# Attention units in pairs: seven TensorE visits of two units each in the first layer

## The diff under test

Units 10 to 23 are mixed in pairs (e, e + 1), at steps 2 and 10 of a block, where each unit had a visit of its own at -2, 2, 6 and 10. A visit of a pair reads the state and adds the scores of both units, then scores the next two units, then renews both states. y of even units goes to banks 6 and 7, and the scores of even units to the second halves of these banks. A second place for the scaled k and two more for the scaled r are added: the k in what was the second place of the relu, the r in the room that k and r of units from 8 on leave in `rkv`, as their rows are 48 words and no longer 64. The relu writes to one place from the second block on.

```diff
+    PAIRED = 10
+    SHORT = 2 * 3 * DM + HP - D
...
-    place(2, [(-8, -7, -7), (-5, -4, -3), 1, 4], [], [-2, 2, 6, 10], [5, 6, 12, 12])
+    place(2, [(-8, -7, -7), (-5, -4, -3), 0, 1], [], [-2, 2, 10, 10], [5, 6, 12, 12])
     for m in range(3, BLOCKS):
-        place(m, [-8, -4, 0, 4], [], [-2, 2, 6, 10], [5, 6, 12, 12])
+        place(m, [-9, -7, -1, 1], [], [2, 2, 10, 10], [5, 6, 12, 12])
...
+        kT_pair = g_raw[:, 1, :].rearrange("p (g t) -> p g t", g=PAIRS)
+        kT_of = lambda e: kT_odd if e < UNITS and e % 2 else kT_pair if e >= PAIRED and e % 2 else kT[:, :, :]
+        rT_more = [rkv[:, i, SHORT:SHORT + BT].rearrange("p (g t) -> p g t", g=PAIRS) for i in range(2)]
+        rT_of = lambda e: rT_more[e % 2] if e >= PAIRED and e % 4 >= 2 else rT[:, e % 2, :, :]
...
+        def score_at(e):
+
+            return PAIRS * T if e >= PAIRED and e % 2 == 0 else 0
...
         def y_banks(e):
 
-            return banks_of(e - 2 if 2 <= e < UNITS else e)
+            return (6, 7) if e >= PAIRED and e % 2 == 0 else banks_of(e - 2 if 2 <= e < UNITS else e)
 
         def state_place(e):
 
+            if e >= PAIRED:
+                return (0, 1), (1 - e % 2) * PAIRS * T
...
+        def g_place(n, f):
+
+            return g_raw[:, f % 2 if n == 0 else 0, :]
...
-            for e in range(UNITS, ALL):
+            for e in range(PAIRED, ALL, 2):
+                for i in range(2):
+                    k_times_u(e + i)
+                    times_r(e + i)
+                for i in range(2):
+                    set_diagonal(e + i)
+                if e > PAIRED:
+                    decay(e - 1)
                 if e < LEAVING:
                     tail(e)
+                    tail(e + 1)
                     decay(e)
...
+            def state_products(e):
                 for g in range(PAIRS):
                     for q, i in QUARTERS:
                         rows, cols = slice(q * HP, q * HP + D), slice(i * T, (i + 1) * T)
                         last = nc.tensor.matmul(y(e, g, q, i, D), state[rows, e % 2 * 2 + i, g, :],
+                                                rT_of(e)[rows, g, cols], start=(g == 0), stop=False,
                                                 skip_group_check=True)
                 last.then_inc(state_read, 1)
...
+            def mix_pair(e, s):
+
+                half_loaded(pe, v_loaded, e)
+                if e + 2 < ALL:
+                    pe.wait_ge(k_scaled, e + 4)
+                    pe.wait_ge(r_scaled, e + 4)
+
+                pe.wait_ge(masked, e + 2)
+                pe.wait_ge(g_lo_done, s + 2)
+                pe.wait_ge(y_made, e)
+                pe.wait_ge(state_made, kept(e))
+                state_products(e)
+                mix_scores(e)
+                state_products(e + 1)
+                mix_scores(e + 1)
+                if e + 2 < ALL:
+
+                    pe.wait_ge(y_made, e + 1)
+                    score(e + 2)
+                    score(e + 3)
+
+                    pe.wait_ge(y_made, e + 2)
                     renew_state(e)
+                    renew_state(e + 1)
...
-                if in_bank(s - 2):
+                if n > 0:
+                    act.wait_ge(g_done, s)
+                elif in_bank(s - 2):
                     after(act, g_done, s - 1)
...
+                    if s in beside[MIX_PAIR] and beside[MIX_PAIR][s] < LEAVING:
+                        e = beside[MIX_PAIR][s]
+                        mask(e + 2)
+                        mask(e + 3)
+                        keep_state(e)
...
                     if ahead:
                         square_lo(*ahead)
+                    if s in beside[MIX_PAIR] and beside[MIX_PAIR][s] < LEAVING:
+                        keep_state(beside[MIX_PAIR][s] + 1)
```

More of the change, by code:

```diff
@@ L77, in attention_ffn_kernel @@
     X2_ROOM = -(-PRODUCTS_AT // (2 * W1))
+    assert PAIRED == FLIPPED + 2 and RKV - SHORT >= BT
     assert LATE_SIZE >= 4 * FACTOR_HALF + 2 * DM and PRODUCTS_AT + N2 * HALVES * BT + OUT_AT + OUT_SLOTS * 2 * DM <= N1 * 2 * W1
     assert ROUNDS == 2 * (N2 // 2) and KT == 3
-    TURN, LATER, FLIP, FLIP_K, FLIP_R, SUM, SCORE, MIX, SPLIT = range(9)
-    beside = [{} for _ in range(9)]
+    TURN, LATER, FLIP, FLIP_K, FLIP_R, SUM, SCORE, MIX, SPLIT, MIX_PAIR = range(10)
+    beside = [{} for _ in range(10)]
     def place(m, turns, later, mixes, splits):
@@ L98, in place @@
             assert mixes[i] % 2 == 0
-            beside[MIX][start + mixes[i]] = e
+            if e < PAIRED:
+                beside[MIX][start + mixes[i]] = e
+            elif e % 2 == 0:
+                assert mixes[i + 1] == mixes[i]
+                beside[MIX_PAIR][start + mixes[i]] = e
             beside[SPLIT].setdefault(start + splits[i], []).append(e)
@@ L175, in attention_ffn_kernel @@
         half = lambda e: rkv[:, e // 2 % 2, :]
-        rk_of_half = lambda e, x: half(e)[:, 2 * x * RK:2 * (x + 1) * RK].rearrange("p (h d) -> p h d", d=HP)
+        rk_of_half = lambda e, x: half(e)[:, 2 * x * RK:2 * (x + 1) * RK].rearrange("p (h d) -> p h d", d=HP) \
+            if e < FLIPPED else half(e)[:, 2 * x * DM:2 * (x + 1) * DM].rearrange("p (h d) -> p h d", d=D)
         flat_rk = lambda e, x: half(e)[:, (2 * x + e % 2) * RK:(2 * x + e % 2 + 1) * RK]
-        rk_heads = lambda e, x: flat_rk(e, x).rearrange("p (h d) -> p h d", d=HP)[:, :, 0:D]
+        rk_heads = lambda e, x: flat_rk(e, x).rearrange("p (h d) -> p h d", d=HP)[:, :, 0:D] if e < FLIPPED else \
+            half(e)[:, (2 * x + e % 2) * DM:(2 * x + e % 2 + 1) * DM].rearrange("p (h d) -> p h d", d=D)
+        v_at = lambda e: 4 * RK if e < FLIPPED else 4 * DM
         blocks_at = lambda e: X2 + KT * BT - 4 * BT if e // 2 * 2 == FLIPPED else e // 2 % 2 * 4 * BT
@@ L184, in attention_ffn_kernel @@
         blocks_of = lambda e, x: blocks_of_half(e, x)[:, e % 2 * BT:(e % 2 + 1) * BT]
-        v_of_half = lambda e: half(e)[:, 4 * RK:4 * RK + 2 * DM].rearrange("p (h d) -> p h d", d=D)
-        v_flat = lambda e: half(e)[:, 4 * RK + e % 2 * DM:4 * RK + (e % 2 + 1) * DM + HP - D]
+        v_of_half = lambda e: half(e)[:, v_at(e):v_at(e) + 2 * DM].rearrange("p (h d) -> p h d", d=D)
+        v_flat = lambda e: half(e)[:, v_at(e) + e % 2 * DM:v_at(e) + (e % 2 + 1) * DM + HP - D]
         g_flat = g_raw[:, :, :].rearrange("p a t -> p (a t)")
@@ L194, in attention_ffn_kernel @@
         kT_odd = x2_flat[:, 2 * BT:3 * BT].rearrange("p (g t) -> p g t", g=PAIRS)
-        kT_of = lambda e: kT_odd if e < UNITS and e % 2 else kT[:, :, :]
+        kT_pair = g_raw[:, 1, :].rearrange("p (g t) -> p g t", g=PAIRS)
+        kT_of = lambda e: kT_odd if e < UNITS and e % 2 else kT_pair if e >= PAIRED and e % 2 else kT[:, :, :]
+        rT_more = [rkv[:, i, SHORT:SHORT + BT].rearrange("p (g t) -> p g t", g=PAIRS) for i in range(2)]
+        rT_of = lambda e: rT_more[e % 2] if e >= PAIRED and e % 4 >= 2 else rT[:, e % 2, :, :]
         scores_of = lambda e: in_places(g_flat[:, (e - 2) * BT:(e - 1) * BT]) if 2 <= e < UNITS else \
@@ L329, in squared, with scored_by @@
         def squared(n, f):
-            return hid[f % 2][:, :] if in_bank(n * N1 + f) else g_raw[:, f % 2, :]
+            return hid[f % 2][:, :] if in_bank(n * N1 + f) else g_place(n, f)
+        def g_place(n, f):
+            return g_raw[:, f % 2 if n == 0 else 0, :]
+        def scored_by(e):
+            return e // 2 * 2 + 2 if e >= PAIRED else e + 1
         def cols_of(e):
@@ L673, in _ @@
             decay(3)
-            for e in range(UNITS, ALL):
+            for e in range(UNITS, PAIRED):
                 k_times_u(e)
                 times_r(e)
+                tail(e)
+                set_diagonal(e)
+                decay(e)
+            for e in range(PAIRED, ALL, 2):
[6 more added lines that the diff above has]
+                    decay(e - 1)
                 if e < LEAVING:
                     tail(e)
-                set_diagonal(e)
-                if e < LEAVING:
+                    tail(e + 1)
                     decay(e)
@@ L748, in score @@
                         rows, cols = slice(q * HP, q * HP + D), slice(i * T, (i + 1) * T)
-                        to = bank[score_banks(e)[q]][cols, g * T:(g + 1) * T]
-                        last = nc.tensor.matmul(to, kT_of(e)[rows, g, cols], rT[rows, e % 2, g, cols],
+                        to = bank[score_banks(e)[q]][cols, score_at(e) + g * T:score_at(e) + (g + 1) * T]
+                        last = nc.tensor.matmul(to, kT_of(e)[rows, g, cols], rT_of(e)[rows, g, cols],
                                                 start=True, stop=True)
@@ L756, in y @@
                 return bank[y_banks(e)[i]][row:row + n, g * T:(g + 1) * T]
+            def state_products(e):
+                for g in range(PAIRS):
+                    for q, i in QUARTERS:
+                        rows, cols = slice(q * HP, q * HP + D), slice(i * T, (i + 1) * T)
+                        last = nc.tensor.matmul(y(e, g, q, i, D), state[rows, e % 2 * 2 + i, g, :],
```

(82 more changed lines are left out.)

## The program it belongs to

```python
for t in range(S):
    cur = np.einsum('bhd,bhe->bhde', u[None] * kt, vt)
    y[:, :, t] = np.einsum('bhd,bhde->bhe', rt, state + cur)
    state = w[None, :, :, None] * state + np.einsum('bhd,bhe->bhde', kt, vt)
...
h = x @ w_in             # x is y, 3072 x 384; w_in 384 x 2048
g = np.maximum(h, 0.0) ** 2
x = g @ w_out            # 2048 x 384
...
out = ((x @ w_a) * (x @ w_b)) @ w2_out   # 384 x 1536, 1536 x 384
```

## Baseline

| what | value |
|---|---|
| median of 3 runs | 890.32 us (889.55 to 891.01) |
| the profiled execution: its time, its span | 890.83 us, 889.1 us |
| TensorE busy, share of the span | 880.8 us, 99% |
| VectorE, ScalarE, GpSimd busy | 545.6, 364.2, 270.5 us |
| chain that ended last | TensorE 96%, VectorE 1%, GpSimd 1% |
| granted TensorE clock | 1.00 of full speed |

### Profiler output for the unedited kernel

The page is one execution under the profiler, slowest core; times in us unless marked ns, Lnnn a source line. Parts: engine busy times, 40 slices in busy tenths (PEclk is TensorE's granted clock), DMA queues, the critical chain, the costliest instruction groups (busy, mean ns, idle before and its releaser), DMA issues.

```text
span 889.1 us, 16971 instructions
## 1 busy us (share of the span) xinstructions
PE 880.8 (99%) x6848; PEld 754.1 (85%) x6848; DVE 545.6 (61%) x748; ACT 364.2 (41%) x593; POOL 270.5 (30%) x304
## 2 busy tenths in 40 slices
PE   8999999999999999999999999999999999999998
PEld 7788888888888888888888888998888999888998
DVE  8678656555555555433645687764778765677532
ACT  4534333333233333334434554344454344455332
POOL 7356322223222231020003444342253332342041
PEclk9999999999999999999999999999999999999999
DMA  9987536635355241023005121125122023120013
GB/s 153 183 147 145 95 48 126 95 69 94 53 82 104 29 72 55 1 72 124 1 1 178 54 71 45 36 63 178 54 72 63 19 65 105 54 71 22 14 46 81
DMA packets 184028, 67.57 MB, mean 76 GB/s; under 512 B 148493, under 2 KB 182414, under 8 KB 183950
## 3 DMA queue, kind: packets, MB, share of 16 engines
q1 hardware_dynamic: 176496, 61.18, 31.2%
q10 hardware_dynamic: 7454, 5.31, 2.5%
HBM read 52.69 MB, written 9.44 MB: 70 GB/s over the span
## 4 chain that ended last, share of the span: by engine, by line
PE 96%; DVE 1%; POOL 1%; issue 1%; ACT 0%; ACTq 0%; DMA 0%; DVEq 0%; POOLq 0%
PE banks L856 21%; PE banks L988 10%; PE banks L986 10%; PE banks L987 10%; PE banks L883 8%; PE banks L884 7%; PE banks L887 7%; PE banks L1034 6%; PE banks L1040 6%; PE banks L1035 6%; PE banks L774 1%; PE banks L750 1%; PE banks L787 1%; PE banks L720 1%; PE banks L797 1%
## 5 line engine op out<-in xcount | busy, mean ns | idle before, releaser
L856 PE MATMUL banks<-xT,weights 128*128 128x512 f32 x864 | 211.7, 390 | 0.8 <-DVE weights L412 0.8
L856 PEld LDWEIGHTS banks<-xT,weights 128*128 128x128 f32 x864 | 161.8, 188 | 34.8 <-DVE weights L412 1.3
L1574 DVE TENSOR_TENSOR partial<-banks,partial 128x512 f32<-128x512 f32 x144 | 98.5, 690 | 77.7 <-PE banks L988 77.3
L1239 ACT ACTIVATE partial<-banks 128x512 f32<-128x512 f32 x144 | 86.2, 599 | 132.7 <-PE banks L988 129.0
L1436 DVE TENSOR_TENSOR g_lo<-banks,g_hi 128x512 fp32r<-128x512 f32 x94 | 65.0, 692 | 115.1 <-ACT g_hi L1100 115.0
L1100 ACT ACTIVATE g_hi<-banks 128x512 fp32r<-128x512 f32 x94 | 56.4, 600 | 147.6 <-PE banks L887 108.3
L883 PE MATMUL banks<-g_hi,weights 128*128 128x512 f32 x288 | 114.8, 399 | 0.0
L884 PE MATMUL banks<-g_hi,weights 128*128 128x512 f32 x288 | 112.2, 390 | 0.0
L986 PE MATMUL banks<-x_parts,factor_slots 128*128 128x512 f32 x264 | 102.7, 389 | 0.0
L988 PE MATMUL banks<-x_parts,factor_slots 128*128 128x512 f32 x264 | 102.7, 389 | 0.0
L987 PE MATMUL banks<-x_parts,factor_slots 128*128 128x512 f32 x264 | 102.7, 389 | 0.0
(11 more groups left out here) (146 smaller groups left out, 1461.4 us busy)
## 6 DMA issues: line engine op xcount, KB each, us to landing
stage<-in_moe_w_a SPq DMA_DIRECT2D x18, 384.0 KB, 3.3
stage<-in_moe_w_b SPq DMA_DIRECT2D x18, 384.0 KB, 3.2
out_raws<-in_moe_w_out SPq DMA_DIRECT2D x36, 192.0 KB, 2.4
rkv<-in_v SPq DMA_DIRECT2D x24, 192.0 KB, 4.4
x_dram<-stage SPq DMA_DIRECT2D x6, 768.0 KB, 3.5
xT<-x_dram SPq DMA_DIRECT2D x6, 768.0 KB, 5.9
xT<-y_pad SPq DMA_DIRECT2D x22, 144.0 KB, 2.8
stage<-in_moe_w_out ACTq DMA_DIRECT2D x13, 192.0 KB, 3.8
```

The source lines that it names most:

```text
L856: return nc.tensor.matmul(hid[f % 2][:, :], w_part(kt), xT[:, q, x_part, kt, :], start=start, stop=stop)
L1239: nc.scalar.activation(partial[:, q % 2, to, :], round_banks[q % 2][at][:, :], ACT.Copy)\
L1574: nc.vector.tensor_tensor(part, round_banks[q % 2][at][:, :], part, ALU.add).then_inc(summed, 1)
```

## On the chip

The edit cost 2.4% of the run time.

The changed kernel took 911.05 us (median of 6 runs, 908.86 to 915.33) against 889.53 us for the kernel before on the same chip: ratio 1.0242, 95% interval 1.0227 to 1.0256, 21.5 us slower. The forecast was 893.2 us, at most 895.0. The profiled execution was the longest of the six, 915.33 us; its span is 24.5 us longer than that of before (913.6 against 889.1).

A forecast was written before the change was run, and what follows sets the result against it. TensorE was taken to bound the kernel, with 96% of the chain that ended last; -1.5 + 3.8 + 0.6 + 0.8 - 0.6 = about +3 us gave 893.2 us, range 890.9 to 895.0.

The forecast's parts named there:

- follow each other without idle time: Premise where the change acts: TensorE's products run without gaps, so only TensorE time or a new wait moves the end.
- The number of products stays, and seven visits of fourteen go: -1.5 us.: TensorE's visits: same products, seven fewer times going in and out at about 0.22 us each, -1.5 us.
- Step 18, with flips in both steps before it, should wait some 0.6 us.: TensorE at step 18: waits some 0.6 us because of earlier flips, part of +0.8 us for moved flips.
- 0.29 us each, 13 new ones: Pair visits: mix_scores(e) waits for state_products(e) with no score between to hide it, 13 new waits of 0.29 us, +3.8 us.
- There is no slack: Step just before a visit: flips move there, g_lo ends about with the up products; with step 18's wait, +0.8 us.
- The renewal now waits until ScalarE has taken the second y.: State renewal in pair visits: second y taken about 0.1 us late in six visits, +0.6 us.
- The last pair, -0.6 us: Last pair of units: no longer pays twice for scattered waits, perhaps -0.6 us.

## Afterwards

### Why the prediction was wrong

The sign was right and the size was off by seven times: +3 us was forecast, +21.5 measured. The main cause of the outcome was not in the sum at all: **TensorE runs out of instructions in the pair visits.** With the slow products behind the gaps, that is 12.0 of the 24.5 us in the profiled run. The step that failed is the premise that TensorE's products "follow each other without idle time" in a pair visit as they did in single ones. The second cause, the flips of units 10 and 11 one and three steps earlier, was in the sum, far too small: 0.6 us against 7.8.

**1. "The number of products stays, and seven visits of fourteen go: -1.5 us."** Here the sets of a pair were taken at the price of a single visit's. I counted products and entries, and not how many instructions come in a row. A product is a weight load and a matmul, and a pair visit has 8 sets of 64 such instructions, 512, where a single visit had 256. TensorE's 2 x 6848 instructions come in 54 packets, 254 to a packet, waits not counted. The seven gaps of the pair visits lie 758, 762, 758, 762, 252 and 758 TensorE instructions behind one another, counted in the trace: three packets' worth, or one. So they come where one packet's instructions end, whichever product stands there. What happens shows in the longest gap. TensorE, then the DMA share in 40 slices from 366.0 to 369.3 with the instruction queue (packets, MB, share of 16 engines):

```profile
366.78 0.66 PE L837 MATMUL banks<-rkv,k_tail 64*48 64x48 f32 x41
369.25 0.48 PE L837 MATMUL banks<-rkv,k_tail 64*48 64x48 f32 x23 [1.81 <-issue]
```

```profile
DMA  0000000900000000000000000578899736323036
...
q8 instruction: 1, 0.02, 2.5%
```

One instruction packet starts in the eighth slice, at about 366.6; 2.5% of 16 x 3.3 us is 1.3 us, so it lands at about 367.9, and the products go on at 369.25, 1.3 us later. No semaphore stands between product 41 and product 42. Small products use an instruction in about 7 ns (0.47 us for 64), so a packet's worth is gone in 1.9 us; a packet of 1.3 us that can be used 1.3 us after it landed takes 2.6. In a run of 512 what is at hand was mostly not enough; runs of 256 did not go dry in this layer's steps of the kernel before, and one of the six did, by 0.6 to 0.7 us, in each kernel with the pair visits cut. The Trainium skill, "Advanced Engine Details and Errata", ISA Cache, states a line of 16 KB, 256 instructions, and only two such lines; packets of 254 instructions and pair visits that go dry 256 to 508 instructions after their start agree with it. It also gives TensorE 128 KB, which eight lines would fill; with that much at hand such runs should not go dry, and the runs speak against it.

Two runs show it as the cause. With the pair visits cut in three by big products the kernel took 905.5 us, not 911.05, although the cuts themselves cost 3.8 us, and one gap was left where there were seven. And the kernel before, with its single visits merely lengthened to 512 instructions by repeated scoring, had gaps in six of the seven: 915.55 us in a single run, where the added products account for 903.

**2. After some of the long gaps TensorE ran at half clock.** Granted clock (third figure from the end) in stretches of the changed kernel: the scoring and the rest of step 18, what followed the gap above, and the step after it:

```profile
128.71:135.69 6.98, 6.98 (x138) 6.17 (x138) 2.47 (x4) 0.60 (x1) 3.80 (x4) 0.54 0.35 43
...
369.25:372.84 3.59, 3.59 (x33) 2.87 (x34) 0.56 (x1) 0.00 (x0) 0.83 (x1) 0.70 0.26 61
372.84:377.56 4.72, 4.72 (x20) 3.81 (x18) 1.86 (x3) 1.20 (x2) 0.00 (x0) 0.87 0.03 8
```

0.54 is nearly all at 1.2 GHz instead of 2.4; a set of small products took 0.86 us there instead of 0.47. TensorE had stood still for 1.45 and 2.44 us before the first of these, for 1.81 us before the second. A gap of 1.84 us at step 58 was followed by such a stretch too (0.72 from 328.33 to 331.50). So a wait on the bounding engine can cost more than its length: the gap of 1.81 us came with a step 2.95 us longer than one without gaps (12.01 against 9.06) and 0.64 us more in the next.

**3. "Step 18, with flips in both steps before it, should wait some 0.6 us."** This is the term that was mis-sized: steps 17 and 18 took 7.8 us more (4.2 us of late starts, 2.9 us of slow products at half clock behind them, 0.5 us for the scoring of unit 11 that moved there), and with the flips and this scoring alone put back the kernel took 904.09 us, 7.0 us less. I had seen that two flips follow each other, but not that the first needs a block whose loading had been issued just before (the chain goes from the issuing queue through that transfer to the flip), that VectorE, which took its work in order here, held back the squares and low parts of the up products behind them, and that the wait would be followed by half the clock. How much the block and how much the two flips in a row have of it was not tried apart; the trace has 1.98 us of waiting for the block.

**4. "0.29 us each, 13 new ones", the wait for the state products.** Right: state to scores took 0.74 and 0.72 us in a pair, 0.25 to 0.27 us over a set of 0.47.

**5. "There is no slack" for g_lo, the low parts that VectorE makes, at the start of a visit.** Right in kind, but the sum had 0.2 us for it (0.8 less the 0.6 of step 18), and six pair visits that begin 0.33 us late make 2.0. g_lo itself was no later than in the kernel before: at one of these visits it ended at 205.18, the up products at 205.22.

```profile
204.49 0.69 DVE L1519 TENSOR_TENSOR g_lo<-banks,g_hi 128x512 fp32r<-128x512 f32 x1 [0.21 <-ACT g_hi L1172]
```

But a pair waits for g_lo ahead of its state products, where a single visit waited behind them; and from g_lo's release TensorE's queue went through three wait instructions, from 205.22 to 205.49, before the first weight load at 205.52. That these could not pass earlier because g_lo's stands first is likely, not tried apart; the last pair, with no flips in the step before it, began without the 0.33 us.

**6. "The renewal now waits until ScalarE has taken the second y."** Not seen: in the changed kernel's visits the renewals followed the scoring at once (in one, sets at 365.85, 366.32 and 366.78; ScalarE's copy of the second y had ended at 366.70).

**7. The last pair, -0.6 us, since it "no longer pays twice for scattered waits":** -0.55 us measured, but that the numbers agree is luck. The last two units had five sets of small products in the kernel before and have four now, as the scoring of unit 23 stands in the pair ahead (and that of unit 11 at step 18), and a set costs 0.47 us; the waits gave back some 0.1. So the pairs without gaps cost 4.6 - 0.1 = 4.5 us, where their terms (all but the 0.6 us of step 18) made 2.5; most of what was missing came from outside the sum of the products.

### What to carry to other kernels

Where many small products follow each other, count instructions as well as product time: a run that uses up a fetched block faster than the next one arrives stalls the engine, however few the cycles of each product. Putting such work together to save the cost of going in and out can lose more than it saves; keep runs short, with long products between, or leave them apart: even with the pairs cut and the flips as before the kernel took 900.14 us, 10.4 more than with single visits. And before work is moved a step earlier on an engine that runs in order, look up when its data lands, and what stands behind it in that engine's queue for the engine that bounds the kernel.

### What the runs showed of the hardware

- TensorE's instructions come in packets of about 254, each 0.9 to 1.7 us on its queue; in the seven gaps of the pair visits the products went on 1.25 to 1.59 us after a packet had landed. In the profile such a gap is "issue" in the middle of a set, with a semaphore nowhere near.
- One wait in the changed kernel is put down to ScalarE's copy of y (1.18 us, before the scoring at step 58), but the copy that this scoring needs had ended at 322.87 and the scoring began at 324.62; an instruction packet landed at 323.0. It is very likely another shortage of instructions: it stands three packets' worth behind the gap before it, and with the flips as before the same visit stops a little earlier, inside the scores times v, where the profile names no engine:

```profile
315.56 0.21 PE L828 MATMUL banks<-scores,rkv 64*64 64x64 f32 x1 [1.06 <-issue]
```

- Going from small products to big ones costs TensorE about 0.1 us (0.34 us from the first big product to the second, where it is 0.23 within a row), and six big products between two runs of small ones took 1.59 instead of 1.36 us.
- The length of a gap alone does not decide whether the clock falls: after 1.81 and 1.84 us the changed kernel ran at half clock, while after a gap of 1.84 us in the kernel with the flips as before, and of 2.39 us in the lengthened kernel before, the granted clock stayed at 1.00. What decides it stays open. It fits that the times of the changed kernel scatter more (908.86 to 915.33 us) than those of the kernel before (889.13 to 891.01): the longest run has the lowest mean clock, 0.991 against 0.994 to 0.996 in the others.
